# Items 0 and 1 of the expert stage: weight splits moved from Pool to DVE and interleaved, a second pair of transposed-token buffers, and other counts of filler transposes

## The edit

Item 0's w1 chunks 0, 1 and 2 stay with Pool; its other chunks and all of w2, and all of item 1's w1, are split by DVE. The high and low parts of the transposed tokens get two buffers each, used in turn. PE, ACT and DVE get an order of their own for item 0: product 1 of item 0 is cut in two around item 1's transposes, ACT and DVE split item 1's chunks as item 0's product releases them, and the second half of item 0's ReLU is made by DVE. The counts of filler transposes are 42, 16 and 18 instead of 32, 18 and 10, and six more stand ahead of the first product. In the parts left out, SP skips a wait on Pool's count where that is zero, and the names of the two buffers get an index.

```diff
--- before.py
+++ after.py
@@ -626,10 +626,10 @@
     cols = rt["item_column"].shape[1]
 
     def pool1(i):
-        return (0, 1, 2, 3) if i == 0 else (1, 4)
+        return {0: (0, 1, 2), 1: ()}.get(i, (1, 4))
 
     def pool2(i):
-        return (1, 5)
+        return () if i == 0 else (1, 5)
 
     def by_pool(mine, s, last_c):
 
@@ -645,6 +645,7 @@
         def sem(name):
             return ctx.enter_context(nc.semaphore(name))
 
+        xT_hi, xT_lo = ([a, sb(f"{name}1", [P, C1, P], F32R)] for a, name in ((xT_hi, "xT_hi"), (xT_lo, "xT_lo")))
         w2_hi, w2_lo = sb("w2_hi", [P, C2, DM], F32R), sb("w2_lo", [P, C2, DM], F32R)
         x_g = [sb(f"x_g{u}", [P, X]) for u in range(2)]
         h_sb = sb("h_sb", [P, F])
...
@@ -790,7 +792,6 @@
             lo1(0)
             gather(0, 0)
             gather(1, 1)
-            lo2(0, pool2(0))
 
             def body(n, u):
                 if n >= 2:
@@ -821,18 +822,18 @@
                 pe.matmul(ps_rank, counts[:, :], rt["tiles_before"][:, :, :].rearrange("p j e -> p (j e)"), start=False, stop=True).then_inc(s_rank, 1)
 
             def place():
-                keep_running(pe, 32, spare, consts["ident"])
+                keep_running(pe, 42, spare, consts["ident"])
                 for j in range(J):
                     if j % T == 0:
                         pe.wait_ge(s_place, j // T + 2)
                     last = pe.matmul(ps_slot, in_lane[j], in_item[:, j, :], start=j == 0, stop=j == J - 1)
                 last.then_inc(s_put, 1)
-                keep_running(pe, 18, spare, consts["ident"])
+                keep_running(pe, 16, spare, consts["ident"])
                 pe.wait_ge(s_place2, 1)
                 for j in range(J):
                     last = pe.matmul(ps_ranked, in_lane[j], in_item_ranked[:, j, :], start=j == 0, stop=j == J - 1)
                 last.then_inc(s_put2, 1)
-                keep_running(pe, 10, spare, consts["ident"])
+                keep_running(pe, 18, spare, consts["ident"])
 
             def transpose_x(n, u):
                 pe.wait_ge(s_xg[u], uses(n, u))
@@ -865,9 +866,9 @@
                     for half in range(2):
                         some = slice(half * H1, (half + 1) * H1)
                         out = ps_h[:, half, 0:H1]
-                        pe.matmul(out, xT_hi[:, c, :], w1_hi[:, c, some], start=c == 0, stop=False)
-                        pe.matmul(out, xT_hi[:, c, :], w1_lo[:, c, some], start=False, stop=False)
-                        last = pe.matmul(out, xT_lo[:, c, :], w1_hi[:, c, some], start=False, stop=c == C1 - 1)
+                        pe.matmul(out, xT_hi[n % 2][:, c, :], w1_hi[:, c, some], start=c == 0, stop=False)
+                        pe.matmul(out, xT_hi[n % 2][:, c, :], w1_lo[:, c, some], start=False, stop=False)
+                        last = pe.matmul(out, xT_lo[n % 2][:, c, :], w1_hi[:, c, some], start=False, stop=c == C1 - 1)
                     last.then_inc(s_1, 1)
 
             def transpose_h(n, u):
@@ -931,7 +932,12 @@
                 if n > 0:
                     product2(n - 1, 1 - u, C2 // 2, C2)
 
-            for n in range(items):
+            keep_running(pe, 6, ps_h[:, 1, 0:P], consts["ident"])
+            product1(0, 0, C1 // 2)
+            transpose_x(1, 1)
+            product1(0, C1 // 2, C1)
+            transpose_h(0, 0)
+            for n in range(1, items):
                 body(n, n % 2)
             for j in range(3):
                 transpose_tile(j)
@@ -961,15 +967,15 @@
             def x_hi_first():
 
                 act.wait_ge(s_x0, 1)
-                act.copy(xT_hi[:, 0:3, :], ps_x[:, 0, 0:3 * P].rearrange("p (c r) -> p c r", c=3)).then_inc(s_x0, 1)
+                act.copy(xT_hi[0][:, 0:3, :], ps_x[:, 0, 0:3 * P].rearrange("p (c r) -> p c r", c=3)).then_inc(s_x0, 1)
                 act.wait_ge(s_xt, 1)
-                act.copy(xT_hi[:, 3:6, :], ps_x[:, 1, 0:3 * P].rearrange("p (c r) -> p c r", c=3)).then_inc(s_xhi, 1)
+                act.copy(xT_hi[0][:, 3:6, :], ps_x[:, 1, 0:3 * P].rearrange("p (c r) -> p c r", c=3)).then_inc(s_xhi, 1)
 
             def x_hi(n):
                 act.wait_ge(s_xt, n + 1)
-                if n > 0:
-                    act.wait_ge(s_1, n * C1)
-                out = xT_hi[:, :, :].rearrange("p (b c) r -> p b (c r)", b=2)
+                if n > 1:
+                    act.wait_ge(s_1, (n - 1) * C1)
+                out = xT_hi[n % 2][:, :, :].rearrange("p (b c) r -> p b (c r)", b=2)
                 act.copy(out, ps_x[:, :, 0:3 * P]).then_inc(s_xhi, 1)
 
             def relu(n, half):
...
@@ -1028,7 +1034,15 @@
             for c in range(C2):
                 hi2(0, c)
             x_hi_first()
-            for n in range(items):
+            for c in range(2):
+                hi1(1, c)
+            x_hi(1)
+            for c in range(2, C1 - 1):
+                hi1(1, c)
+            relu(0, 0)
+            hi1(1, C1 - 1)
+            h_hi(0, 0)
+            for n in range(1, items):
                 body(n, n % 2)
             for c in range(C2 // 2, C2):
                 hi2(items - 1, c)
@@ -1169,17 +1183,22 @@
 
             def x_lo_first():
                 dve.wait_ge(s_x0, 2)
-                dve.tensor_tensor(xT_lo[:, 0:3, :], ps_x[:, 0, 0:3 * P].rearrange("p (c r) -> p c r", c=3),
-                                  xT_hi[:, 0:3, :].bitcast(F32), ALU.subtract).then_inc(s_x0, 1)
+                dve.tensor_tensor(xT_lo[0][:, 0:3, :], ps_x[:, 0, 0:3 * P].rearrange("p (c r) -> p c r", c=3),
+                                  xT_hi[0][:, 0:3, :].bitcast(F32), ALU.subtract).then_inc(s_x0, 1)
                 dve.wait_ge(s_xhi, 1)
-                dve.tensor_tensor(xT_lo[:, 3:6, :], ps_x[:, 1, 0:3 * P].rearrange("p (c r) -> p c r", c=3),
-                                  xT_hi[:, 3:6, :].bitcast(F32), ALU.subtract).then_inc(s_xlo, 1)
+                dve.tensor_tensor(xT_lo[0][:, 3:6, :], ps_x[:, 1, 0:3 * P].rearrange("p (c r) -> p c r", c=3),
+                                  xT_hi[0][:, 3:6, :].bitcast(F32), ALU.subtract).then_inc(s_xlo, 1)
 
             def x_lo(n):
                 dve.wait_ge(s_xhi, n + 1)
-                out = xT_lo[:, :, :].rearrange("p (b c) r -> p b (c r)", b=2)
-                high = xT_hi[:, :, :].bitcast(F32).rearrange("p (b c) r -> p b (c r)", b=2)
+                out = xT_lo[n % 2][:, :, :].rearrange("p (b c) r -> p b (c r)", b=2)
+                high = xT_hi[n % 2][:, :, :].bitcast(F32).rearrange("p (b c) r -> p b (c r)", b=2)
                 dve.tensor_tensor(out, ps_x[:, :, 0:3 * P], high, ALU.subtract).then_inc(s_xlo, 1)
+
+            def relu_first():
+
+                dve.wait_ge(s_1, C1)
+                dve.tensor_scalar(h_sb[:, H1:F], ps_h[:, 1, 0:H1], 0.0, None, ALU.max).then_inc(s_relu, 1)
 
             def h_lo(n, u):
                 dve.wait_ge(s_hhi, n + 1)
...
@@ -1216,14 +1235,12 @@
             ranks()
             ids_of_slots()
             experts_of_items()
-            for c in range(C1):
+            ranks_of_slots()
+            for c in range(C1 - 1):
                 lo1(0, c)
-            for c in range(C2 // 2):
-                lo2(0, c)
-            ranks_of_slots()
             x_lo_first()
-            for c in range(C2 // 2, C2):
-                lo2(0, c)
+            lo1(0, C1 - 1)
+            lo2(0, 0)
 
             def body(n, u):
                 more = n < items - 1
@@ -1243,7 +1260,19 @@
                     for c in range(C1 // 2, C1):
                         lo1(n + 1, c)
 
-            for n in range(items):
+            lo1(1, 0)
+            lo1(1, 1)
+            lo2(0, 1)
+            x_lo(1)
+            lo1(1, 2)
+            relu_first()
+            lo1(1, 3)
+            lo1(1, 4)
+            h_lo(0, 0)
+            lo1(1, 5)
+            for c in range(2, C2):
+                lo2(0, c)
+            for n in range(1, items):
                 body(n, n % 2)
             copy_y(items - 2, items % 2)
             for c in range(C2 // 2, C2):
```

More of the change, by code:

```diff
@@ L718, in load @@
                         sp.wait_ge(s_lo, by_dve(mine, C, i - 1, last_c))
-                    sp.wait_ge(s_plo, by_pool(mine, i - 1, last_c))
+                    if by_pool(mine, i - 1, last_c) > 0:
+                        sp.wait_ge(s_plo, by_pool(mine, i - 1, last_c))
                     chunks = slice(k * C // 2, (k + 1) * C // 2)
@@ L1003, in in_high @@
                 act.wait_ge(s_in_in[0], 16)
-                act.copy(xT_hi[:, :, :], in_raw[0][:, :, :]).then_inc(s_in0, 1)
+                act.copy(xT_hi[0][:, :, :], in_raw[0][:, :, :]).then_inc(s_in0, 1)
             def body(n, u):
@@ L1208, in in_low @@
                 dve.wait_ge(s_in0, 1)
-                dve.tensor_tensor(xT_lo[:, :, :], in_raw[0][:, :, :], xT_hi[:, :, :].bitcast(F32), ALU.subtract)
+                dve.tensor_tensor(xT_lo[0][:, :, :], in_raw[0][:, :, :], xT_hi[0][:, :, :].bitcast(F32), ALU.subtract)
             choice()
```

## The program it belongs to

```python
batch, n_heads, seq, head_dim = (4, 12, 448, 64)
# q and k RMS-normed; scores, softmax, times v -> x, 1792 x 768
N, D, E, F = (1792, 768, 8, 1024)
xn = x / (np.linalg.norm(x, axis=-1, keepdims=True) + 1e-06)
en = expert_emb / (np.linalg.norm(expert_emb, axis=-1, keepdims=True) + 1e-06)
logits = xn @ en.T / tau
expert_idx = np.argmax(logits, axis=1)
...
for e in range(E):
    mask = expert_idx == e
    h = np.maximum(x[mask] @ w1[e], 0.0)
    out[mask] = gate_w[mask, None] * (h @ w2[e])
...
n_tokens, d_model, d_ff = (1792, 768, 2048)
h = x @ w_in
g = np.maximum(0.01 * h, h)
return (g @ w_out).astype(np.float32)
```

## Where the time went without the edit

| what | value |
|---|---|
| time, median of 3 runs | 1233.09 us (1232.17 to 1233.21) |
| the profiled execution: time, span | 1231.05 us, 1229.3 us |
| PE busy over the span | 1191.8 us (97%) |
| DVE, ACT, POOL busy | 887.3 us (72%), 744.6 us (61%), 591.6 us (48%) |
| one w1 split (128x1024): DVE, POOL mean | 2228 ns, 2591 ns |
| one w2 split (128x768): DVE, POOL mean | 1181 ns, 2517 ns |
| slot ids written by DVE (L1123) | starts 340.87 us, takes 0.18 us |
| Pool's four splits of item 0's w1 (L781) | start 333.09 us, take 9.50 us |
| transposes of the tokens start: item 0, item 1 | 347.23 us, 359.90 us |
| splits on DVE from 344.20: two of w1, then three of w2 | 2.34 us, 2.68 us |
| DVE's last w1 splits of item 1 end | 372.2 us |

### Profiler output for the unedited kernel

The page is one execution under the profiler, slowest core; times in us unless marked ns, Lnnn a source line. Parts: engine busy times, 40 slices in busy tenths (PEclk is TensorE's granted clock), DMA queues, the critical chain, the costliest instruction groups (busy, mean ns, idle before and its releaser), DMA issues. The chain is left out here.

```text
span 1229.3 us, 21445 instructions
## 1 busy us (share of the span) xinstructions
PE 1191.8 (97%) x7168; PEld 1076.1 (88%) x7168; DVE 887.3 (72%) x1132; ACT 744.6 (61%) x1388; POOL 591.6 (48%) x635
## 2 busy tenths in 40 slices
PE   5999999999889999999999999999999999999997
PEld 3888888888778999999999988999999999999997
DVE  6999999998778999999999994555442245552232
ACT  5999999999646887887787762333331222222222
POOL 7998888887266767766876752222000010000010
PEclk9999999999989999999999999999999999999999
DMA  2244333322114554564464144333544321113353
GB/s 73 74 127 121 102 107 102 89 71 50 26 39 151 223 170 168 214 248 154 144 242 155 40 142 113 108 103 103 168 129 129 109 96 53 52 52 103 91 166 103
DMA packets 101756, 144.76 MB, mean 118 GB/s; under 512 B 32137, under 2 KB 72841, under 8 KB 101649
## 3 DMA queue, kind: packets, MB, share of 16 engines
q1 hardware_dynamic: 96048, 115.72, 30.4%
q0 software_dynamic: 5600, 27.68, 6.8%
HBM read 205.83 MB, written 19.34 MB: 183 GB/s over the span
## 5 line engine op out<-in xcount | busy, mean ns | idle before, releaser
L953 ACT CAST w_hi<-w_raw 128x768 fp32r<-128x768 f32 (+1 forms) x294 | 249.5, 930 | 19.9 <-DMA w_raw<-moe_w_in 14.7
L1160 DVE TENSOR_TENSOR w_lo<-w_raw,w_hi 128x1024 fp32r<-128x1024 f32 x82 | 179.8, 2228 | 1.3 <-ACT w_hi L953 1.3
L781 POOL TENSOR_TENSOR w_lo<-w_raw,w_hi 128x1024 fp32r<-128x1024 f32 x44 | 113.9, 2591 | 90.5 <-ACT w_hi L953 90.4
L1168 DVE TENSOR_TENSOR w_lo<-w_raw,w_hi 128x768 fp32r<-128x768 f32 x126 | 141.0, 1181 | 0.0
L1520 ACT ACTIVATE small_h<-ps_f 128x448 f32<-128x448 f32 x64 | 34.9, 545 | 163.5 <-PE ps_f L1390 163.5
L418 ACT ACTIVATE probs<-ps_s,neg_max 112x448 f32<-112x448 f32 x192 | 122.8, 650 | 0.2 <-DVE neg_max L485 0.2
L1608 DVE TENSOR_TENSOR g_sb<-ps_f,small_h 128x448 f32<-128x448 f32 x64 | 39.9, 624 | 112.5 <-ACT small_h L1520 112.5
L485 DVE TENSOR_REDUCE neg_max<-ps_s 112x2 f32<-112x896 f32 x96 | 104.0, 1084 | 21.3 <-PE ps_s L296 21.2
L1486 POOL DMA_INDIRECT out_rows<-y_sb,out_index x9 | 9.6, 1065 | 227.2 <-ACT o_sb L1545 178.6
L788 POOL TENSOR_TENSOR w_lo<-w_raw,w_hi 128x768 fp32r<-128x768 f32 x42 | 105.4, 2517 | 26.9 <-ACT w_hi L953 26.5
L898 PE MATMUL ps_y<-w_hi,hT_hi 128*128 128x384 f32 x336 | 116.7, 347 | 1.4 <-issue 1.4
(11 more groups left out here) (243 smaller groups left out, 3357.1 us busy)
## 6 DMA issues: line engine op xcount, KB each, us to landing
w_raw<-moe_w_in SPq DMA_DIRECT2D x80, 1536.0 KB
out_raw<-moe_w_out_in SPq DMA_DIRECT2D x64, 384.0 KB, 3.2
in_raw<-moe_w_in_in SPq DMA_DIRECT2D x32, 384.0 KB
qk_raw<-q_in SPq DMA_DIRECT2D x48, 112.0 KB, 2.1
qk_raw<-k_in SPq DMA_DIRECT2D x48, 112.0 KB, 2.2
v_raw<-v_in SPq DMA_DIRECT2D x48, 112.0 KB, 2.0
x_rows<-x_tok SPq DMA_DIRECT2D x48, 112.0 KB, 2.6
w_raw<-moe_w_in SPq DMA_DIRECT2D x6, 512.0 KB, 4.0
```

Source lines behind the costliest of these rows:

```text
L781: pool.tensor_tensor(w1_lo[:, c, :], w1_raw[:, c, :], w1_hi[:, c, :].bitcast(F32), ALU.subtract).then_inc(s_w1plo, 1)
L953: act.copy(out[:, c, :], raw[:, c, :]).then_inc(s_hi, 1)
L1160: dve.tensor_tensor(w1_lo[:, c, :], w1_raw[:, c, :], w1_hi[:, c, :].bitcast(F32), ALU.subtract).then_inc(s_w1lo, 1)
L1168: dve.tensor_tensor(w2_lo[:, c, :], w2_raw[:, c, :], w2_hi[:, c, :].bitcast(F32), ALU.subtract).then_inc(s_w2lo, 1)
```

## Forecast, written ahead of the run

PE was taken as bound by a serial chain from attention's end to the second expert block; 1.4 + 1.7 + 2.5 + 3.0 = 8.6 us at best, less 2.1, about 6.5 us, gave 1226.6 us, range 1223.8 to 1231.0.

## On the chip

Change in run time: -0.53%.

The changed kernel takes 1226.06 us (median of 5 runs, 1224.1 to 1226.9) where the kernel before takes 1232.17 (median of 5, 1231.18 to 1233.21). The ratio is 0.9947, 95% interval 0.9936 to 0.9957: faster by 0.5%. The profiled execution took 1224.75 us, its span is 1223.0 us.

What follows compares the result with a forecast made beforehand.

Steps and rivals of the forecast that it cites:

- a DVE queue that holds by little: DVE, item 0: five more splits of about 1.2 us each; queue ends about 370, when PE's second weight product has just begun.
- a surviving half-clock stretch: PE between attention and the second expert block: short pauses of about 0.5 us remain; one half-clock stretch may survive, at 1.7 us.
- The start of the first product: Item 0's first product on PE: starts at about 348.6, 1.4 us earlier, with PE's fills bounding the transposes.
- the gather of the token rows: Pool's first gather: three splits instead of four ahead of it take some 1.7 us from that path.
- The clock in the first product: Item 0's product: fills in the pauses remove half clock, about 8.2 us at full clock against 9.9, worth up to 1.7.
- The pause between the two products: Between item 0's and item 1's products: 4.3 us fall to about 1.8 without transposes, with split ReLU and ready splits; 2.5 less.
- Item 1's product: Second expert item's product: about 8.2 us at full clock against 11.2 with its 1.0 us wait, worth up to 3.0.
- The way to a slower kernel: All seventeen DVE splits at 1.96 us beside Pool: queue ends near 383, about 1235 us; chance of slower 0.06.

## Looking back

### Why the prediction was right, and which of its terms were not

The forecast was 1226.6 us in a range of 1223.8 to 1231.0; the measured median is 1226.06, ratio 0.9947. The forecast sum was a gain of 8.6 us at best, less 2.1 us for a DVE queue that holds by little and a surviving half-clock stretch, so 6.5 us off the 1233.09 us of the kernel before. Measured beside each other the two kernels differ by 6.1 us (1232.17 and 1226.06). The gain was there almost to the full, 8.1 us; the 2.1 us were a guess of nearly the right size for reasons that did not occur. What took 2.4 us back was something that the forecast had not looked at. So the mechanism of the gain was forecast, and the closeness of the total is in part luck.

**Main cause.** TensorE (PE) stood on a serial chain through the routing step and the first two expert items, and the change shortens that chain by 8.1 us: the stretch from the first routing matmul to the start of item 2's first product falls from 53.07 to 44.95 us. It divides as follows.

- *The start of the first product: forecast 1.4 us, measured 1.95.* The forecast took the gather of the token rows as the thing that counted, issued 1.7 us earlier. It was issued about 0.7 us earlier (341.48 against 342.77, attention ending 0.6 us earlier too), since it came 1.04 us behind the slot ids although Pool was free. The transposes of item 0's tokens then started 0.88 us earlier in the chain. The other 1.07 us were won behind them, by an edit that the forecast does not name: the low parts of the tokens stood behind three w2 splits on DVE (2.68 us), and the change puts those splits behind them, so that TensorE's wait fell from 1.93 to 0.18 us. The new filler transposes alone did not bring this: with them in the kernel before, at a clock of 1.00, the start was as late as ever (17.60 against 17.64 us after the first routing matmul). Without them, with all the rest of the change, 0.5 us were won. Giving Pool fewer splits is a condition. With its old share put back in the new order, the start was 2.5 us later, and only 0.67 of that came with the gather: a DVE split took 5.17 us beside Pool's two, against 1.21 alone, and TensorE waited 1.97 us for the low parts of the tokens behind it. In the kernel before, this did not happen ahead of the first product, where Pool was still busy with its second gather. The Trainium skill (GPSIMD Engine Reference, section Specifications) says that GpSimd shares its memory interfaces with VectorE and contends with DVE instructions that have two inputs from SBUF. A split is such an instruction, and the trace agrees, with 5.17 against 1.21 us.
- *The clock in the first product: forecast 1.7 us, measured 1.5* (9.92 us before; 4.21 and 4.18 for the two halves after). With the new filler transposes alone in the kernel before, this product took 8.33 us at a granted clock of 1.00, as well. With the old fills in the new order it was at 1.00 too, so in these profiles either was enough. In the kernel before, the clock fell inside this product behind a wait of 1.93 us that followed a routing chain with a half-clock stretch of its own. It did not fall there behind a wait of 2.02 us after a chain at 1.00, nor behind one of 1.40 us after a chain with such a stretch.
- *The pause between the two products: forecast 4.3 to 1.8 us, measured 4.31 to 1.79.* But the forecast let item 1's transposes vanish from the pause; they moved into the first product, where they cost 0.58 us. The net is 1.9 us and not 2.5. This is the one step of the sum that was wrong in its logic.
- *Item 1's product: forecast 11.2 to 8.2 us, measured 11.23 to 8.49.* The wait of 1.0 us for a split and the half-clock stretch behind the pause both went. Of the 0.3 us that are missing, about 0.2 are 36 matmuls that each take 6 ns more, the cause of the next point: with the two pairs of buffers exchanged this product took 8.31 us.

**What was not foreseen.** From item 2 to item 20 the changed kernel loses 2.42 us (328.50 against 326.08). Each product 1 that reads the transposed tokens from the second pair of buffers takes 8.40 us instead of 8.18, one matmul 396 ns instead of 389; that makes 1.9 us, and the rest lies in product 2. With the second pair used in turn in the kernel before, and nothing else, the time rose from 1231.93 to 1234.33 us. With the second pair kept for item 1 alone, the 326.2 us of before came back and the median was 1223.96 us. With the pairs exchanged, the even items were the slow ones. The forecast treated a second buffer as free.

**DVE.** Five more splits were forecast to bring DVE's queue to its end at about 370 us, with little slack. It ended at 367.07: a w2 split took 0.88 us once Pool was still, where 1.2 had been assumed, which is the mean of the kernel before (1181 ns, Pool's company included). The way to a slower kernel, seventeen splits at 1.96 us, needed Pool at work beside them, and the change took just that away.

**What holds the gain.** With all of the change but the interleaving and the second pair, ten runs spread from 1226.2 us (mean clock 0.998) to 1231.3 (0.993), median 1227.85. At full clock it is as fast as the changed kernel, which has the better order and pays for the second pair. In all nine profiles of kernels with the interleaving, the first product ran at full clock (its first half took 4.2 to 4.3 us), though some of their other executions show a lower mean clock (0.994 or 0.995). The routing chain fell to half clock in all three profiles with the old fills and in three of eleven with the new ones, which suggests that the new fills make the fall rarer and shows that they do not rule it out. How much of the gain in the mean is owed to the clock falling less often was not separated.

### What to carry to other kernels

In a serial start-up phase, ask which engine runs beside which: a helper engine that shares memory interfaces with the main elementwise engine can delay it by more than it takes off (here 4.0 us on one split, 5.17 instead of 1.21, for two splits of 0.9 us taken off), so keep its work out of the stretch in which something waits for the other. Put what the next product waits for ahead of what is only needed later: moving three splits behind the tokens' low parts was worth 1.1 us. A second buffer is worth having where the order needs it and is to be timed by itself elsewhere: its price per matmul was 6 ns, over 9 items 1.9 us, a quarter of what the new order won. When a program's times fall in groups, compare the granted clock of the profiled runs before reading a difference of 1 to 5 us as an effect of an edit, and measure stretches between two instructions in the trace, which repeated here within 0.1 us wherever the clock was the same.

### What the runs showed of the hardware that was not expected

- A 128x128 by 128x512 matmul takes 389 ns with its stationary operand in one pair of buffers and 396 ns in another, at the same granted clock, for all 36 of a product. The slow pair was slow at two places 83 KB apart (8.40 us for the product at both) and nearly so when moved by 64 bytes (8.35). Only the first pair, which lies next to the w1 parts at the upper end of the memory, was fast. The weight loads show no difference (188 ns in both). What decides was not found. The two pairs also differ in that the first has its low part below its high part and the second the other way round; no run changed that.
- The Trainium skill (SBUF — State Buffer, section Who interferes with whom) says that PE never waits on another engine at the memory's engine ports. No run here contradicts that: when the two pairs were exchanged, the 6 ns went with the pair, in the even items instead of the odd. But it is a dependence of PE's rate on which buffer it reads.
- TensorE's granted clock fell from 1.00 (2.4 GHz) to 0.50 (1.2 GHz) in one execution of a program and not in another, after the same instructions on PE: in the kernel before with the new fills, 16 small matmuls and 18 fills took 7.3 us in one execution and 4.5 in the next, 0.5 of it a wait for rows.
- Pool issued the first gather 1.04 us after the slot ids were written, although its last split had ended 1.8 us before the issue; where its queue ran past that point, the gather followed the last split by 0.2 us.
- Pool's second gather kept it busy for 5.67 us beside five splits on DVE (1.17 us each for w1, 0.89 for w2, none of them slowed), and for 0.95 us where DVE had only small operations. Beside two of Pool's own splits it was DVE that was slowed.
